# Routing tokens by expert and tile: seven token tiles ranked beside the last dense product, and an inversion into 72 virtual slots

## What was changed

The choice is made in two parts: tiles 0 to 6 on VectorE between the last two additions into `acc`, tiles 7 and 8 after the last logits. Sums of the early one-hot rows over tiles are taken on VectorE, so the ranks are two products for the early tiles and a few small ones for the late. A token's virtual slot is its expert times nine plus its tile within the expert, which needs no start of the expert; `vals` is a product of two one-hot masks with 72 columns. Source rows and gates are inverted by two products instead of one. The table has a fifth row that maps each real slot to its virtual one, and the loop on VectorE reads `source`, `dest` and `gate` through it. ScalarE makes the copy of the last transposed tile, which VectorE made before. The transposition of tile 7 comes two steps earlier in the last down product. GpSimd makes seven of the nine masks, VectorE two. The products of unused data go from 12 and 18 to 6 and 6.

```diff
@@ -46,14 +46,16 @@
 
 W2_FIRST = 3
 TURN_AT = {3: ((4, 0, None),), 4: ((2, 1, 0), (5, 2, 1)), 5: ((2, 3, 2), (5, 4, 3)), 6: ((4, 5, 4),),
-           7: ((4, 6, 5),), 8: ((4, 7, 6),)}
-WARM_RANKED, WARM_GATHERED = 12, 18
+           7: ((4, 6, 5),), 8: ((2, 7, 6),)}
+EARLY = 7
+WARM_SOURCED, WARM_GATED = 6, 6
...
 L1_BANKS, L2_BANKS = 4, 3
 SLOTS = NT + E2
-NS = SLOTS + 2
...
@@ -516,10 +526,7 @@
             def logits(tt):
                 if tt == 0:
                     pe.wait_ge(S["en_ready"], 1)
-                if tt == NT - 1:
-                    pe.wait_ge(S["x1t_last"], 1)
-                else:
-                    pe.wait_ge(S["x1t_copied"], tt + 1)
+                pe.wait_ge(S["x1t_copied"], tt + 1)
                 for d in range(DT):
                     last = pe.matmul(PM[:, tt * E2:(tt + 1) * E2], x1T[tt % 2][:, d, :], enT[:, d, :],
                                      start=(d == 0), stop=(d == DT - 1))
@@ -554,6 +561,19 @@
             with pe.Fori(1, E1 - 1) as e:
                 expert(e)
             expert(E1 - 1, routing=True)
+            ohf = onehot[:].rearrange("p t e -> p (t e)")
+            ew, te = EARLY * E2, NT * E2
+
+            def ranks_early():
+                pe.wait_ge(S["consts_ready"], 1)
+                pe.wait_ge(S["cum_ready"], 1)
+                cumf = cum[:].rearrange("p t e -> p (t e)")
+                pe.matmul(L1[3][:, 0:ew], ones[:], cumf[:, 0:ew], start=True, stop=False)
+                pe.matmul(L1[3][:, 0:ew], tri[:], ohf[:, 0:ew], start=False, stop=True).then_inc(S["early_ready"], 1)
+                for k in range(2):
+                    pe.matmul(L2[0][:, k * E2:(k + 1) * E2], ones[:], cumf[:, ew:], start=(k == 0), stop=False)
+
+            ranks_early()
             turn_tokens(NT - 1)
             logits(NT - 2)
             logits(NT - 1)
-            pe.wait_ge(S["consts_ready"], 1)
-            pe.wait_ge(S["oh_ready"], 1)
-            te = NT * E2
-            ohf = onehot[:].rearrange("p t e -> p (t e)")
-            pe.matmul(L1[2][0:te, 0:P], ohf, ones[:], start=True, stop=True).then_inc(S["counts_ready"], 1)
-            pe.matmul(L1[3][:, 0:te], tri[:], ohf, start=True, stop=False)
-            pe.wait_ge(S["counts_copied"], 1)
-            pe.matmul(L1[3][:, 0:te], counts[0:te, :], preceding[0:te, 0:te], start=False, stop=True)
-            pe.matmul(L1[2][:, P:P + E2], counts[0:te, :], preceding[0:te, te:], start=True, stop=True) \
-                .then_inc(S["rank_ready"], 1)
-            keep_warm(WARM_RANKED)
-            pe.wait_ge(S["vals_ready"], 2)
-            for tt in range(NT):
-                pe.wait_ge(S["spots_ready"], tt + 1)
-                last = pe.matmul(L1[0][:, 0:2 * NS], spots[:, tt, :], vals[:, tt].rearrange("p a s -> p (a s)"),
-                                 start=(tt == 0), stop=(tt == NT - 1))
-            last.then_inc(S["inverse_ready"], 1)
-            keep_warm(WARM_GATHERED)
+            pe.wait_ge(S["oh_ready"], 2)
+            pe.matmul(L2[0][:, E2:2 * E2], ones[:], ohf[:, ew:ew + E2], start=False, stop=False)
+            pe.matmul(L2[0][:, 0:2 * E2], tri[:], ohf[:, ew:te], start=False, stop=True).then_inc(S["rank_ready"], 1)
+            for k, of in enumerate((cum[:, EARLY, :], onehot[:, NT - 2, :], onehot[:, NT - 1, :])):
+                last = pe.matmul(L2[1][:, 0:E2], ones[:], of, start=(k == 0), stop=(k == 2))
+            last.then_inc(S["totals_ready"], 1)
+
+            def invert(bank, a):
+                for tt in range(NT):
+                    if a == 0:
+                        pe.wait_ge(S["vals_ready"], 1 if tt < EARLY else 2)
+                        pe.wait_ge(S["spots_ready"], min(tt, EARLY - 1) + 1)
+                    last = pe.matmul(bank[:, 0:NV], spots[:, tt, :], vals[:, tt, a, :],
+                                     start=(tt == 0), stop=(tt == NT - 1))
+                return last
+
+            invert(L1[0], 0).then_inc(S["inverse_ready"], 1)
+            keep_warm(WARM_SOURCED)
+            pe.wait_ge(S["vals_ready"], 3)
+            invert(L1[1], 1).then_inc(S["gates_ready"], 1)
+            keep_warm(WARM_GATED)
 
...
@@ -735,13 +758,10 @@
                 act.activation(xnorm[:, tiles], sqsum[:, tiles], ACT.Sqrt).then_inc(S["nx_ready"], 1)
 
             for tt in range(NT):
-                if tt == NT - 1:
-                    act.wait_ge(S["l2_free"], L2_BANKS + NT * E1)
-                else:
-                    act.wait_ge(S["x1t_ready"], tt + 1)
-                    if tt >= 2:
-                        act.wait_ge(S["lg_ready"], tt - 1)
-                    copy(x1T[tt % 2][:].rearrange("p d q -> p (d q)"), L1[tt % 2][:]).then_inc(S["x1t_copied"], 1)
+                act.wait_ge(S["x1t_ready"], tt + 1)
...
@@ -957,9 +977,38 @@
                     relu_lo(e, 2, f)
                 weights_lo(0, e + 2)
                 for tt in range(TPC, NT):
+                    if routing and tt == NT - 1:
+                        choose(slice(0, EARLY))
+                        sum_early()
                     add_expert(e, tt)
                 if not routing:
...
+            def choose(T):
+                n = tiles_of(T)
+                dve.wait_ge(S["lg_ready"], T.stop)
+                chain(dve.tensor_reduce(top[:, T], logit[:, T, :], AX.X, ALU.max))
+                chain(tt_(onehot[:, T, :], logit[:, T, :], over_e(top, T), ALU.is_equal))
+                chain(tt_(preferences[:, T, :], onehot[:, T, :], prefer[:].unsqueeze(1).to_broadcast([P, n, E2]),
+                          ALU.mult))
+                chain(dve.tensor_reduce(pick[:, T], preferences[:, T, :], AX.X, ALU.max))
+                tt_(onehot[:, T, :], preferences[:, T, :], over_e(pick, T), ALU.is_equal).then_inc(S["oh_ready"], 1)
+
+            def sum_early():
+                dve.wait_ge(S["oh_ready"], 1)
+                chain(tt_(cums[:], onehot[:, 0:EARLY, :].rearrange("p s e -> p e s").unsqueeze(1)
+                          .to_broadcast([P, EARLY + 1, E2, EARLY]),
+                          lessE[:, 0:EARLY + 1, 0:EARLY].unsqueeze(2).to_broadcast([P, EARLY + 1, E2, EARLY]),
+                          ALU.mult))
+                dve.tensor_reduce(cum[:], cums[:], AX.X, ALU.add).then_inc(S["cum_ready"], 1)
...
+            def places_of(T, ranks):
+
+                n = tiles_of(T)
+                chain(tt_(preferences[:, T, :], ranks[:, 0:n * E2].rearrange("p (t e) -> p t e", e=E2),
+                          onehot[:, T, :], ALU.mult))
+                chain(dve.tensor_reduce(rank[:, T], preferences[:, T, :], AX.X, ALU.add))
+                chain(tt_(above[:, T, :], rank[:, T].unsqueeze(2).to_broadcast([P, n, NT - 1]),
+                          steps[:, 1:NT].unsqueeze(1).to_broadcast([P, n, NT - 1]), ALU.is_ge))
+                chain(dve.tensor_reduce(tileno[:, T], above[:, T, :], AX.X, ALU.add))
+                dve.scalar_tensor_tensor(out=spot[:, T], in0=tileno[:, T], scalar=-float(P), in1=rank[:, T],
+                                         op0=ALU.mult, op1=ALU.add).then_inc(S["spot_ready"], 1)
+
+            def slots_of(T):
+                n = tiles_of(T)
+                chain(tt_(tilehot[:, T, :], tileno[:, T].unsqueeze(2).to_broadcast([P, n, NT]),
+                          slotno[:, 0:NT].unsqueeze(1).to_broadcast([P, n, NT]), ALU.is_equal))
+                chain(tt_(marked[:, 0, T, :], onehot[:, T, :], over_e(tokno, T), ALU.mult))
+                marks(0, T)
+
+            def marks(a, T):
+                n = tiles_of(T)
+                tt_(vals[:, T, a, :].rearrange("p t (e k) -> p t e k", k=NT),
+                    marked[:, a, T, :].unsqueeze(3).to_broadcast([P, n, E2, NT]),
+                    tilehot[:, T, :].unsqueeze(2).to_broadcast([P, n, E2, NT]), ALU.mult).then_inc(S["vals_ready"], 1)
+
+            early, late, every = slice(0, EARLY), slice(EARLY, NT), slice(0, NT)
+            dve.wait_ge(S["early_ready"], 1)
+            places_of(early, L1[3])
+            slots_of(early)
             dve.wait_ge(S["nx_ready"], 2)
             chain(dve.tensor_scalar(xnorm[:], xnorm[:], NEPS, None, ALU.add))
             chain(dve.reciprocal(rnorm[:], xnorm[:]))
-            dve.wait_ge(S["lg_ready"], NT)
-            logit = PM[:, 0:NT * E2].rearrange("p (t e) -> p t e", e=E2)
-            chain(dve.tensor_reduce(top[:], logit, AX.X, ALU.max))
-            chain(tt_(onehot[:], logit, over_e(top[:]), ALU.is_equal))
-            chain(tt_(preferences[:], onehot[:], prefer[:].unsqueeze(1).to_broadcast([P, NT, E2]), ALU.mult))
-            chain(dve.tensor_reduce(pick[:], preferences[:], AX.X, ALU.max))
-            tt_(onehot[:], preferences[:], over_e(pick[:]), ALU.is_equal).then_inc(S["oh_ready"], 1)
-            chain(tt_(scaled[:], logit, over_e(top[:]), ALU.subtract))
-            tt_(shifted[:], scaled[:], over_e(rnorm[:]), ALU.mult).then_inc(S["shift_ready"], 1)
-
-            te = NT * E2
-            dve.wait_ge(S["counts_ready"], 1)
```

(172 more changed lines are left out.)

## What the kernel has to compute

```python
# attention with queries averaged in pairs (2 batches, 8 heads, 1152 keys, head size 64)
scores = scale * np.matmul(q_pool, k.transpose(0, 1, 3, 2))
attn = softmax(scores)
x = rows_of(attn @ v)                          # 1152 tokens x 512

for e in range(4):                             # first mixture: every expert sees every token
    out += p[:, e:e+1] * (relu(x @ w1[e]) @ w2[e])
x = out

xn = x / (norm(x) + 1e-6); en = emb / (norm(emb) + 1e-6)
logits = xn @ en.T / tau                       # 1152 x 8
expert_idx = argmax(logits, axis=1)            # second mixture: one expert per token
gate_w = softmax(logits)[arange, expert_idx]
for e in range(8):
    mask = expert_idx == e
    out[mask] = gate_w[mask, None] * (relu(x[mask] @ w1[e]) @ w2[e])
```

## Baseline

| what | value |
|---|---|
| time, median of 3 runs | 873.56 us (873.52 to 874.13) |
| profiled execution, its own time | 874.57 us |
| profiled execution, span | 872.8 us |
| TensorE busy | 844.4 us (97%) |
| VectorE busy | 399.0 us (46%) |
| ScalarE busy | 310.4 us (36%) |
| GpSimd busy | 243.7 us (28%) |
| granted TensorE clock, mean | 0.986 of full |

### Its profile

One profiled execution on the slowest core, in us unless ns is written; L12 is line 12 of the kernel. 1 busy time (PEld: TensorE's weight loads), 2 busy tenths in 40 slices (PEclk: granted clock), 3 DMA queues, 4 the chain that ended last, 5 costly groups with the idle time before them and its releaser, 6 DMA issues.

```text
span 872.8 us, 13192 instructions
## 1 busy us (share of the span) xinstructions
PE 844.4 (97%) x4734; PEld 721.4 (83%) x4735; DVE 399.0 (46%) x627; ACT 310.4 (36%) x508; POOL 243.7 (28%) x229
## 2 busy tenths in 40 slices
PE   6799999999999999999999999999999899999996
PEld 6677787878778998898989989899988678878885
DVE  3567676867683523231234213142231542886225
ACT  2455565656551412120202203031141221775233
POOL 5769777977943000000000000000000311242112
PEclk9899999999999999999999999999999799999999
DMA  7752443425002202020022002020001052686310
GB/s 189 232 150 72 101 103 99 107 69 136 15 14 98 97 1 97 1 97 0 1 97 96 0 0 96 0 97 13 25 25 37 24 197 80 226 325 230 117 37 25
DMA packets 27944, 74.79 MB, mean 86 GB/s; under 512 B 3703, under 2 KB 3703, under 8 KB 27904
## 3 DMA queue, kind: packets, MB, share of 16 engines
q1 hardware_dynamic: 25504, 67.35, 25.0%
q0 software_dynamic: 2240, 6.30, 2.2%
q10 hardware_dynamic: 160, 0.59, 0.3%
HBM read 69.50 MB, written 5.77 MB: 86 GB/s over the span
## 4 chain that ended last, share of the span: by engine, by line
PE 89%; DVE 3%; DMA 2%; issue 1%; ACT 1%; POOL 0%; DVEq 0%; POOLq 0%; ACTq 0%
PE L L501 23%; PE L L439 23%; PE ring L412 8%; PE scores L378 8%; PE L L632 7%; PE L L606 7%; PE ring L391 6%; PE scores L400 1%; DVE negmax L833 1%; PE L L614 1%; DMA out<-o,destc 1%; ACT a L663 1%; DMA xr<-token_rows,sourcec 1%; PE PM L524 1%; PE L L589 1%
## 5 line engine op out<-in xcount | busy, mean ns | idle before, releaser
L439 PE MATMUL L<-xTh,w1h 128*128 128x384 f32 x384 | 128.8, 335 | 0.0
L439 PE MATMUL L<-xTh,w1l 128*128 128x384 f32 x384 | 128.6, 335 | 0.0
L439 PE MATMUL L<-xTl,w1h 128*128 128x384 f32 x384 | 128.5, 335 | 0.0
L701 ACT ACTIVATE hh<-L 128x384 fp32r<-128x384 f32 x96 | 46.5, 489 | 201.2 <-PE L L439 201.2
L501 PE MATMUL L<-w2h,hh 128*128 128x512 f32 x288 | 114.5, 398 | 0.0
L501 PE MATMUL L<-w2h,hl 128*128 128x512 f32 x288 | 113.9, 395 | 0.0
L501 PE MATMUL L<-w2l,hh 128*128 128x512 f32 x288 | 113.7, 395 | 0.0
L1097 POOL IOTA counts<- 128x128 f32 x1 | 0.2, 243 | 403.9 <-PE L L573 403.9
L932 DVE SCALAR_TENSOR_TENSOR hl<-L,hh 128x384 fp32r<-128x384 f32 x96 | 52.8, 556 | 123.8 <-ACT hh L701 123.4
L663 ACT ACTIVATE a<-scores,negmax 128x1152 f32<-128x1152 f32 x72 | 88.0, 1222 | 41.6 <-DVE negmax L833 41.6
L939 DVE SCALAR_TENSOR_TENSOR acc<-L,pw,acc 128x512 f32<-128x512 f32 x36 | 27.0, 750 | 160.0 <-PE L L501 160.0
(11 more groups left out here) (188 smaller groups left out, 1418.7 us busy)
## 6 DMA issues: line engine op xcount, KB each, us to landing
raw<-in_v SPq DMA_DIRECT2D x48, 512.0 KB, 5.5
raw<-in_w SPq DMA_DIRECT2D x32, 512.0 KB, 5.4
rawK<-in_kT SPq DMA_DIRECT2D x32, 288.0 KB, 4.6
rawQ<-in_qT SPq DMA_DIRECT2D x30, 288.0 KB, 5.8
V<-in_vr SPq DMA_DIRECT2D x16, 288.0 KB, 3.0
token_rows<-acc SPq DMA_DIRECT2D x9, 256.0 KB, 2.0
rawQ<-in_qT ACTq DMA_DIRECT2D x2, 288.0 KB, 6.2
xr<-token_rows,sourcec POOLq DMA_INDIRECT x14, 3.9
```

Of the source, the lines that this page charges most:

```text
L439: last = pe.matmul(L1[i % L1_BANKS][:, 0:CW], w[:, d, wf], x[:, cols], start=(n == 0), stop=(n == 3 * DT - 1))
L701: act.activation(hh[c % 2][:, f, :], L1[i % L1_BANKS][:, 0:CW], ACT.Relu) \
```

## Measured

Change in run time: +0.62%.

The changed kernel took 878.25 us (median of 6 runs, 877.3 to 880.18) beside 873.54 us (871.25 to 875.85) for the kernel before: ratio 1.0062, 95% interval 1.0045 to 1.0079. It is slower by 0.6%, where 870.3 us was forecast.

What follows compares the result with a forecast made beforehand. TensorE was taken to bound the loop, the change acting on the routing stretch before it: inversion 6 us sooner, 3.5 us of it gained at the transposes, loads perhaps taking back 0.3 us; forecast 870.3 us, range 868.6 to 872.6.

Steps and rivals of the forecast that it cites:

- the price of the two register loads: VectorE's slot loop: two more register loads for each slot may take back 0.3 us.
- TensorE bounds the loop: Slot loop: the reason given for the two more register loads on VectorE taking back only 0.3 us.
- strongest case for the other side: Loop: low clock at its start, and loads delaying split hidden rows 0.3 us every slot; 875.5 us; slower given 0.05.
- The gain of the router: Routing stretch before the loop: transposes at about 694 instead of 697.54, 3.5 us gained.
- The chain: From last sum to inversion: choice ends about 682.4, inversion ready near 685.9, 6 us sooner.
- the early choice and its sums: Before the last sum: about 2.6 us of work, said to fit beside the last product.
- the early rank products: Routing stretch: said to hide under the 0.75 us sum.
- ranks 0.5: Right after the late choice at about 682.4: ranks were to take 0.5 us.
- last two inversion steps 0.5: End of the chain to the inversion: its last two steps were to take 0.5 us.
- The gates: Behind the source list: five operations, one on 648 elements, roughly 2 us.
- The table: Behind the source list: fifteen small operations and five copies, about 4.8 us; complete near 693, later than before.
- the fewer warming products: Start of the loop: would leave the clock at its low level; part of the 875.5 us case.

## Looking back

### Why the prediction was wrong

The main cause of the loss is the price of the two register loads that the change puts at the top of VectorE's slot loop. They were priced at 0.3 us in all, with the reason that TensorE bounds the loop. That step failed. Adding two unused register loads to the kernel before, and nothing else, made it 5.8 us slower (ratio 1.0065, interval 1.0051 to 1.0079), as slow as the changed kernel; adding one made it 2.6 us slower. In the changed kernel TensorE waits 7.5 us for the split hidden rows, five times, once for each slot that follows a change of expert.

TensorE is indeed the busy engine of the loop, but in these slots VectorE splits 9.3 us of weights (4.63 + 3.49 + 1.22) beside the rows in a slot that takes 12.5 us when nothing waits, and its split of the hidden rows sits directly in front of TensorE's down product. The room there was less than one load: with the three loads of the kernel before this split began 0.1 us after that of the weights was done, with five 1.6 us after. A load takes about 0.7 us of the sequencer, and the sum should have been 2 loads x 0.7 us x 5 places, about 7 us. The forecast's strongest case for the other side named this mechanism, that the loads delay the split hidden rows, beside a low clock at the start of the loop, and gave 875.5 us; its size of 0.3 us in every slot was too small for the five slots that count and too large for the others. With the two loads moved to the places of their use, behind queued VectorE work, the changed kernel took 872.8 us instead of 878.25, against 872.99 for the kernel before (ratio 0.9985, interval 0.997 to 1.0).

The gain of the router was also over-estimated: 3.5 us at the start of the loop were forecast, and 1.8 us came, from 22.1 to 20.3 us between the last sum and the first up product (the last addition into `acc` and the first product of the slot loop). These are single executions: with one and two loads added the old router took 21.5 and 22.3 us, and the new one took 20.3 us with the loads moved. The chain was right up to the late choice: the early choice and its sums ran beside the last product (672.4 to 675.3 us), the early rank products lay under the last sum, and the late choice ended 4.5 us after the start of the last sum, where 4.7 was forecast. Behind it, "ranks 0.5" was 1.2 us, and "last two inversion steps 0.5" was wrong in kind: TensorE came to the inversion only after ranks and totals, and the seven early steps, whose inputs had long been there, then ran together with the last two, 18 products in 3.96 us, 0.22 us each at a granted clock of 0.50. The low clock in this stretch could be read from the kernel before (0.66 over ten microseconds), but the durations were taken as if an early input meant an early product. The gates, forecast at roughly 2 us, took 1.8. The table, forecast at 693 us, was complete at 693.8 us in an execution that ran about 1 us ahead, so 1.8 us later than the sum had it.

The clock at the start of the loop was named only as a risk, from the fewer warming products. The low clock did come: the first 18 up products took 5.99 us instead of 4.47. But the reason given is not borne out. The kernel before with one and with two added loads has all its 12 and 18 warming products, and its first 18 up products took 5.94 and 6.01 us. There the last 18 warming products were done in 4.4 us, and TensorE then waited 0.8 and 0.9 us for gathered rows; in the kernel before they took 5.9 us and reached up to the transposes. In all four executions TensorE stood still for 1.6 us between the transposes and the loop. Four products of unused data in this gap brought the changed kernel from 878.25 to 876.57 us, and the version with moved loads from 872.8 to 870.85. Filling the gap was thus worth 1.7 to 2 us, about what the router gained; how often each kernel meets it, and so how much of the loss beside the kernel before it explains, stays open. The Trainium skill ("TensorE: Matmul & The Clock Gate", section "What's actually happening") says that recent activity of TensorE decides between 1.2 and 2.4 GHz. The trace shows both levels (granted 0.50 and 1.00) and agrees in part: in the changed kernel the fall came after a stretch in which TensorE was busy 0.65 of 2.00 us, but the kernel before stayed at 1.00 after one in which it was busy 0.39 of 2.00.

The account for the profiled executions, from the last sum to the end, 6.6 us longer: waits for hidden rows 7.5, the gather wait of 1.9 gone, the router 1.8 saved, the first slot 1.5 lost, and a second fall of the clock after one of the waits, where 21 down products took 6.45 us instead of 4.88. These add up to 6.9 us, 0.3 us more than was measured, and leave out smaller differences both ways: a slot without waits took 12.45 us instead of 12.51. The profiled execution of the changed kernel is the slowest of its six (880.18 us), so the medians, 4.7 us apart, need not have the two falls of the clock in full.

With the loads moved, the four products added and the first rows handled ahead of the table, the routing scheme gives 869.65 us (ratio 0.9956, interval 0.9942 to 0.997): close to the forecast of 870.3, but by other means: the four products are no part of the change, and the kernel before with them was not run.

### What to carry to other kernels

An instruction that never shows as busy can set the time: price register loads by the sequencer's own rows (here 0.7 us each) and count them at the tightest place of the loop, on the engine that feeds the bounding one. Put such a load behind long queued work of its engine and near its use, not at the top of the loop body. When a chain in front of a loop is shortened, look at what TensorE does in the last microseconds before it: with a gap of 1.6 us there, the first slot lost 1.5 us to the clock here, about what the chain had gained. And look at more than one profiled execution: that of the kernel before happened to be the one without this loss.

### What the hardware showed that was not expected

- Five register loads in a row took 3.5 us of VectorE's sequencer, as long as three splits of 128x1024 (3.49 us); they overlap with those splits only as far as the sequencer runs ahead.
- The granted clock fell to 0.50 while TensorE showed 2.00 us busy of 2.00. It fell in the middle of five 512-column products, behind 16 products of 8 columns; with the same place left idle for 1.4 us it fell too. What decides stays open.
- The clock at the start of the loop is not fixed by the kernel's text ahead of it: the same router and the same 18 warming products ran the first 18 up products in 4.47 us in one kernel's profiled execution and in 5.94 and 6.01 us in two others, which differ only by loads in the loop.
- In the kernel before, one gather of rows stood 7.74 us in the chain of waits, beside weight transfers (the DMA engines were busy 0.75 to 1.02 of the time in stretches of 2 us), and held TensorE for 1.9 us. With one added load this wait was 0.8 us, with two it was gone, so the new waits do not simply add to the old one.
